# Moving the first expert's low parts from GpSimd to VectorE, and the last scatter's wait from GpSimd to VectorE, in an attention, MLP and mixture-of-experts kernel

**Profiler page.** How to read it: one execution, slowest core, us unless ns; L and a number is a source line. 1 busy time by engine, 2 the same in 40 slices (tenths; PEclk the granted TensorE clock), 3 DMA queues, 4 the chain that set the end, 5 groups by cost and what they waited for, 6 DMA issues and landing times.

```text
span 629.5 us, 10954 instructions
## 1 busy us (share of the span) xinstructions
PE 600.8 (95%) x3378; PEld 500.4 (79%) x3379; DVE 325.7 (52%) x796; ACT 188.4 (30%) x437; POOL 143.8 (23%) x209
## 2 busy tenths in 40 slices
PE   8999998999999999999999989998999999999994
PEld 4777777889889998999989879876777777777773
DVE  4877787586644554445544785447122228621211
ACT  4988886341010000000010220215222137521121
POOL 5444544995000000000000660010211111111110
PEclk9999999999999999999999999889999999999998
DMA  7966631562010001700010000139311018111010
GB/s 157 201 129 115 158 99 53 156 193 54 1 52 0 1 2 40 277 0 0 0 50 0 0 1 0 51 99 380 140 33 50 33 40 265 50 50 33 33 50 13
DMA packets 76589, 48.12 MB, mean 76 GB/s; under 512 B 54799, under 2 KB 62991, under 8 KB 76560
## 3 DMA queue, kind: packets, MB, share of 16 engines
q1 hardware_dynamic: 72336, 40.03, 23.1%
q0 software_dynamic: 2480, 7.34, 3.5%
q10 hardware_dynamic: 1744, 0.39, 0.3%
HBM read 41.46 MB, written 7.08 MB: 77 GB/s over the span
## 4 chain that ended last, share of the span: by engine, by line
PE 84%; DVE 6%; issue 4%; ACT 2%; DMA 2%; DVEq 1%; SPq 0%; POOL 0%; ACTq 0%; POOLq 0%
PE wide L1138 12%; PE wide L1140 11%; PE wide L1139 11%; PE bank L1138 10%; PE bank L1140 10%; PE bank L1139 10%; PE wide L1126 9%; PE bank L1200 4%; PE wide L1180 3%; DVE h_l L837 2%; PE wide L1302 2%; PE bank L1324 1%; DVE h_h L836 1%; DMA stage<-in_moe_w 1%; ACT p_sc L498 1%
## 5 line engine op out<-in xcount | busy, mean ns | idle before, releaser
L834 DVE TENSOR_SCALAR h_act<-bank,alpha_sb 128x384 f32<-128x384 f32 x62 | 38.3, 617 | 112.2 <-PE bank L1140 112.2
L1138 PE MATMUL bank<-x_hl,wts 128*128 (+1 forms) x248 | 85.3, 344 | 0.0
L1140 PE MATMUL bank<-x_hl,wts 128*128 (+1 forms) x248 | 83.5, 337 | 0.0
L1139 PE MATMUL bank<-x_hl,wts 128*128 (+1 forms) x248 | 83.3, 336 | 0.0
L1138 PE MATMUL wide<-wts,h_h 128*128 128x512 f32 x192 | 76.3, 398 | 7.1 <-DVE h_l L837 5.4
L1140 PE MATMUL wide<-wts,h_l 128*128 128x512 f32 x192 | 75.8, 395 | 0.0
L1139 PE MATMUL wide<-wts,h_h 128*128 128x512 f32 x192 | 75.7, 394 | 0.0
L732 POOL TENSOR_TENSOR wts<-stage,wts 128x1024 fp32r<-128x1024 f32 x8 | 20.0, 2527 | 204.4 <-ACT wts L562 204.4
L1138 PE MATMUL wide<-wts,hg_h 128*128 x120 | 51.4, 428 | 7.0 <-DVE hg_l L1096 7.0
L1096 DVE TENSOR_TENSOR hg_l<-wide,hg_h 128x512 fp32r<-128x512 f32 x30 | 20.7, 691 | 65.8 <-ACT hg_h L589 49.2
L837 DVE TENSOR_TENSOR h_l<-h_act,h_h 128x384 fp32r<-128x384 f32 x64 | 50.8, 794 | 2.2
(11 more groups left out here) (202 smaller groups left out, 1038.7 us busy)
## 6 DMA issues: line engine op xcount, KB each, us to landing
stage<-in_moe_w SPq DMA_DIRECT2D x32, 512.0 KB, 7.3
ring<-in_moe_w_in SPq DMA_DIRECT2D x16, 256.0 KB, 2.8
ring<-in_moe_w_out SPq DMA_DIRECT2D x16, 256.0 KB, 2.8
v_raw<-in_v SPq DMA_DIRECT2D x16, 192.0 KB, 3.0
x_scratch<-x2row SPq DMA_DIRECT2D x4, 768.0 KB, 3.7
k_raw<-in_k SPq DMA_DIRECT2D x14, 192.0 KB, 3.5
q_raw<-in_q SPq DMA_DIRECT2D x14, 192.0 KB, 4.1
v_win<-in_v SPq DMA_DIRECT2D x16, 120.0 KB, 2.9
```

Of the source, the lines that this page charges most:

```text
L834: link(ts(h, acc, 0.0, alpha_sb[:, j:j + 1], ALU.min, ALU.mult))
L1138: pe.matmul(acc, lhs[0], rhs[0], start=start, stop=False)
L1139: pe.matmul(acc, lhs[0], rhs[1], start=False, stop=False)
L1140: return pe.matmul(acc, lhs[1], rhs[0], start=False, stop=stop)
```

**Old kernel.**

| what | us |
|---|---|
| median of 3 runs | 630.24 |
| the profiled execution, its own time | 631.3 |
| its span, first to last instruction | 629.5 |
| PE busy | 600.8 (95%) |
| VectorE busy | 325.7 (52%) |
| ScalarE busy | 188.4 (30%) |
| GpSimd busy | 143.8 (23%) |

**Computes.**

```python
# 1. attention: 2 batches, 8 heads, 768 positions, 64 per head;
#    8 global positions, a local window of 96, linear position bias
a = softmax(scale * q @ k.T + bias, masked);  x = a @ v          # -> x[1536, 512]

# 2. MLP with a leaky activation, hidden width 2048
h = x @ w_in
g = np.maximum(h, 0.0) + alpha * np.minimum(h, 0.0)
x2 = g @ w_out

# 3. top-1 mixture of 8 experts, hidden width 1024
logits = x2 @ w_gate + modality_bias[modality_id]
e_idx = np.argmax(logits, axis=1)                                # one expert for each token
gate_w = softmax(logits)[chosen]
for e in range(8):
    mask = e_idx == e
    out[mask] = gate_w[mask, None] * (np.maximum(x2[mask] @ w1[e], 0.0) @ w2[e])
```

**Patch.** Three edits:

1. The loop of eight subtractions goes from GpSimd's stream. On VectorE the last MLP group is now written out on its own (the hardware loop runs over two groups), and after the activation of chunk j = 6 to 13 it makes the low part of the expert's chunk j - 6 (`split_low`).
2. `scatter` is split in two: the DMA issue, and `stored` (the wait for the landing and the memset). GpSimd leaves `stored` out behind the last scatter. VectorE, behind its last tile, waits for all scatters instead and does one memset.
3. The optional tiles 12 to 18 are nested Ifs: GpSimd leaves at the first tile that isn't there.

```diff
@@ GpSimd
-            for kc in range(KC):
-
-                pool.wait_ge(e_high, kc + 1)
-                pool.tensor_tensor(exp_w(0, kc, 1), stage[:, kc].rearrange("p (m f) -> p m f", m=2),
-                                   exp_w(0, kc, 0).bitcast(F32), ALU.subtract).then_inc(e_low, 1)
...
+
+            def stored(t):
                 pool.wait_ge(y_stored, 16 * t + 16)
                 pool.memset(pool_mark[:, t:t + 1], 0.0).then_inc(yrow_free, 1)
...
-            for t in range(NS):
-                if t + 1 < NT:
-                    gather(t + 2)
-                elif t + 1 < NS:
+            for t in range(NT - 1):
+                gather(t + 2)
+                scatter(t)
+                stored(t)
+
+            def last_tiles(t):
+
+                if t + 1 < NS:
                     with pool.If(n_tiles > t + 1):
                         gather(t + 2)
-                if t < NT:
-                    scatter(t)
-                else:
-                    with pool.If(n_tiles > t):
-                        scatter(t)
+                scatter(t)
+                if t + 1 < NS:
+                    with pool.If(n_tiles > t + 1):
+                        stored(t)
+                        last_tiles(t + 1)
+
+            last_tiles(NT - 1)
@@ VectorE
-            def group(g, first=False):
+            def group(g, first=False, last=False):
...
                     if first and j == FC - 3:
                         tables()
+                    if last and 6 <= j < 6 + KC:
+                        split_low(0, j - 6)
                     if not first:
                         if j == 8:
                             choose(g - 1)
...
-            with dve.Fori(1, NG) as g:
+            with dve.Fori(1, NG - 1) as g:
                 group(g)
+            group(NG - 1, last=True)
...
+
+            dve.wait_ge(y_stored, 16 * n_tiles)
+            dve.memset(credit[:, 14:15], 0.0)
```

More of the change, by code:

```diff
@@ L950, in _, with split_low @@
             per_group = FC * 3 + ROUTE
-            def group(g, first=False):
+            def split_low(o, kc):
+                dve.wait_ge(e_high, o * KC + kc + 1)
+                tt(exp_w(o, kc, 1), stage[:, kc].rearrange("p (m f) -> p m f", m=2), exp_w(o, kc, 0).bitcast(F32),
+                   ALU.subtract).then_inc(e_low, 1)
+            def group(g, first=False, last=False):
                 loop[0], count[0] = g * per_group, start
@@ L1075, in _ @@
             dve.tensor_copy(slot_gate[:], wide[0][:, 0:NW]).then_inc(tables_ready, 1)
[L1077 to L1080, removed]
             def gathered_low(t):
```

**Effect.** Change in run time: -0.88%.

The changed kernel takes 624.22 us, the median of 4 runs (622.57 to 626.05), against 630.15 before (629.84 to 631.23): a ratio of 0.9912, with a 95% interval of 0.9892 to 0.9931. In a second series of six runs on another chip its median is 622.62 against 631.26, a ratio of 0.9877 (0.9855 to 0.9898). The forecast was 623.7 with a range of 622.0 to 626.2. As a gain it was 6.54 us, and the two series give 5.93 and 8.64.

A forecast was written before the change was run, and what follows sets the result against it. PE was taken as the bound (84% of the chain), delayed in MLP group 3, with GpSimd last at the end. Gains of 3.84 + 2.7 = 6.54 us off the 630.24 us median gave 623.7 us, range 622.0 to 626.2.

The forecast's parts named there:

- The group's excess: MLP group 3 takes 3.84 us longer than group 2, as GpSimd's subtractions hold up VectorE's SBUF instructions; all regained.
- The added work: Eight subtractions of 1.22 us on VectorE in group 3 fit idle times of 1.99 us; cost 0.
- The waits for e_high: VectorE's new waits for the high parts in group 3 never stop it; cost 0.
- The end: Behind the last scatter GpSimd drops its wait, memset and eight tests, then takes a 2.61 us DRAIN; gain 2.7 us.
- Two signs: GpSimd's final DRAIN: right if begun within 0.2 us of the scatter's end; wrong, awaiting the DMA, if over 4 us.
- The rival with 625.3 us: At the end GpSimd's DRAIN waits for the scatter's landing, then takes 2.61 us; gain there only 1.1 us; chance 21%.
- The clock behind the MLP: Half-clock stretch in the routing vanishes or one more falls there: 621.7 or 625.7 us; chances 7% and 6%.
- The slower rival: VectorE becomes the bound in group 3's chunks 6 to 13, subtractions held up to 3.29 us: 632.3 us; chance 2%.
- The two places of the sum: MLP group 3 with 3.84 us and the kernel's end with 2.7 us, together 6.54 us.

The follow-up runs named there:

- e4: Kernel before the change with GpSimd's eight subtractions cut to 4 of each 512 columns, the other columns left out: 626.07 us.
- e5: Changed kernel, with GpSimd making each of the eight low parts once more behind VectorE's, nobody waiting before the first gather: 627.44 us.
- e3: Changed kernel with edit 2 undone: GpSimd again waits for the last scatter's landing and does its memset, VectorE doesn't wait: 624.81 us.
- e7: Changed kernel with all eight subtractions in one block behind chunk 14, instead of one behind each of chunks 6 to 13: 633.14 us.
- e2: Kernel before the change with edits 2 and 3 alone, GpSimd keeping its eight subtractions: 628.24 us.

**Why the prediction was right.**

**The group's excess** was 3.84 us by the prediction and 3.96 by the profile: right, in its place and in its cause. That GpSimd's work makes it is shown from both sides, by e4 (little work on GpSimd, no low parts elsewhere: 72.79 us) and e5 (GpSimd's work alone put back: 76.32).

**The added work costs nothing**: right, shown by e4 against the changed kernel, 72.79 and 72.79. The working had one error that did no harm: it added the records' durations as if VectorE started an instruction only when the one before had ended. The waits for e_high stop nobody, as forecast (no idle time ahead of the subtractions); `choose` ended at 363.19, where I had put it at 363.4 (290.17 + 72.9, and the 0.3 us by which this profile starts the group later).

**The end**: 2.7 us forecast, 2.43 measured, of which e3 gives 0.94 to the tests and 1.49 to the wait. There were seven tests and not eight, which changes nothing in the sum, as it was taken from times. The DRAIN ended 2.96 us behind the end of the scatter's issue, where the forecast had 2.70 (626.55 - 623.85). This quarter of a microsecond is the mis-sized term. Two signs went against the prediction by their letter: the DRAIN's record begins with the scatter, 1.0 us ahead of the end of its issue and not up to 0.2 behind it, and it lasts 4.03 us, more than the 4 that were to mean a wait for the DMA. Its end says more than its length. The rival with 625.3 us needed an end 2.6 us behind the landing, some 625.3 on the scale of the profile after, and it was at 624.03. So the DRAIN's 2.6 us don't begin at the landing. That it needs no landing at all is not shown: VectorE's wait for it ended at 622.77, 1.26 us ahead of the DRAIN's end, and the landing lies 1.7 us behind the end of the issue in every profile, so no run can tell which of the two sets the DRAIN's end.

**The clock behind the MLP** was a rival, with 2 us either way. The two profiles of the changed kernel differ by nearly that much (32.03 and 34.31 us for the same stretch), but not as forecast: both had the clock at half for 6.8 us of the routing, and the slower one lost its time in the first tile, where PE waited for the second expert's loads and the clock fell once more. That the size agrees is luck. The changed kernel's ten times lie between 622.25 and 626.25, one of them outside the range. I gave the clock 13% as a case by itself, where such a spread should have been a width on all cases. The forecast of 623.7 lies between the medians of the two series, 624.22 and 622.62, and the gain of 6.54 between 5.93 and 8.64. The two places of the sum gave 6.39, so the sum is right; that the medians come so near it is in part luck too.

**The slower rival** did not happen: the subtractions took 1.22 us beside ScalarE's casts. But e7 shows a slower kernel by its cousin, the cover gone at one place, which the prediction had not as a case since the change spreads the work.

**What to carry to other kernels.**

Work on GpSimd that nobody waits for can still be on the critical path through VectorE: compare the mean duration of the same VectorE instruction with and without GpSimd busy beside it. Moving such work to the engine that was slowed was free here, with pieces of 1.22 us in idle times of 1.99, counted from start to start; pieces of 2.5 us were not. Spread it with one piece in each step of the pipeline, since in one block it cost 8.9 us here, and look at the last step by itself, which has no slack. When two executions of one kernel differ, compare stretch by stretch and go on to the engine that PE waits for: the slow filler was easy to see, but the time was lost some 15 us later. At the end of a kernel look at what the last engine still does behind its last useful instruction, and let another engine take the wait.

**What the runs showed of the hardware that I had not expected.**

- A DRAIN of GpSimd at the end takes 2608 ns, equal in four profiles in which GpSimd had waited for its last scatter, and ends 2.96 us behind the end of the scatter's issue when its record begins with the scatter.
- One test of an absent tile costs about 0.16 us on GpSimd: six fewer end 0.94 us earlier (e3), though the record of each has only 45 to 50 ns.
- GpSimd's 2.4 us instruction can hold up a VectorE instruction of 0.18 us for 2.0 us, when both its inputs are in SBUF; a reduction of 0.18 us with one input was not held up beside it (e5).
- TensorE's clock fell to half at waits of PE, inside the MLP too: for 3.39 us in e2 behind a wait of 1.75, and for the last 9.3 us of the group in e7, within a wait of 7.21. A wait of 1.75 in the kernel before was followed by no fall.
